# Attention in chunks of 64 tokens with a mid-chunk state, y in 64x32 tiles, and a weight fold in plain fp32

### What does this kernel compute?

```
# B=4, H=8, S=768, D=48
for t in range(S):
    cur = einsum('bhd,bhe->bhde', u * k[t], v[t])
    y[t] = einsum('bhd,bhde->bhe', r[t], state + cur)
    state = w[t][..., None] * state + einsum('bhd,bhe->bhde', k[t], v[t])
x = y as (3072, 384)
h = (x @ w1) * (x @ w2) @ w3           # d_ff 1024
x = h @ w_out                          # 384
h = x @ w_in                           # d_ff 2048
out = (h * clip(h + 3, 0, 6) / 6) @ w_out2
```

### What was edited?

Each half of 64 tokens becomes a chunk of its own. The product across the halves, the tree's level 64, the matrix A and ACT's three copies into it are gone. Instead each round forms the k v products of both halves, a state in the middle (`mid`), its decayed copy (`dec`) and the new state. y is formed from blocks of 64 tokens: AS, `mid` and the state enter in matmuls on 64x32 tiles of the array, in two turns. The diagonal is put in by a predicated copy after the last mask. The fold is one plain fp32 product instead of three fp32r ones. The loads at the start are reordered, X and W come whole with their padding (no clears), PE, DVE and POOL set-up shrinks, the w12 remainder moves from POOL to DVE, the slots go from 9 to 8 with new weights, and the down product of the first layer lags by two blocks instead of one.

```diff
-SLOTS = 9
+SLOTS = 8
+LAG = 2
+BUFS = LAG + 1
-FF1_WEIGHT = (1.9, 3.2, 2.7, 3.6, 3.0, 1.2, 1.8, 4.2, 2.8)
+FF1_WEIGHT = (2.9, 3.4, 3.2, 3.4, 2.4, 1.2, 3.3, 5.0)
-FOLD_EARLY = 0.12
+FOLD_EARLY = 0.17
...
-    def pe_across(pe, X):
-        for q in range(Q):
-            for o in range(2):
-                rows = slice(*HEAD[o])
-                last = nc.tensor.matmul(HB[0:HALF, o, q * HALF:(q + 1) * HALF], X[rows, 1, q, 0:HALF],
-                                        X[rows, 0, q, HALF:T], start=True, stop=True)
-        last.then_inc(pe_L, 1)
...
+    def pe_state(pe, n):
         for q in range(Q):
+            bb, p = divmod(q, PAIRS)
+            for half in range(2 if n < KEPT else 1):
+                rows = slice(*ROWS[half])
+                for o in range(2):
+                    last = nc.tensor.matmul(HB[o * HALF:(o + 1) * HALF, half, q * HALF:(q + 1) * HALF],
+                                            kGT[rows, q, o * HALF:(o + 1) * HALF], nv[rows, :, bb, 2 * p + o, :],
+                                            start=True, stop=True)
+        last.then_inc(pe_S, 1)
...
+    def pe_y(pe, n, g):
+        dst = (PT[:, :], HB[:, 0, :])
+        sources = [(1, mid[:])] + ([(0, state[:, g])] if n >= NG else [])
+        for bb in range(GB):
+            for half, source in sources:
+                for p in range(PAIRS):
+                    q, at = bb * PAIRS + p, 2 * T + half * HALF
+                    nc.tensor.matmul(dst[bb][p * HD:(p + 1) * HD, at:at + HALF], source[:, q, HD:2 * HD],
+                                     X[n % 2][:, 0, q, half * HALF:(half + 1) * HALF],
+                                     start=(half == 1), stop=False, skip_group_check=True)
+        for turn in range(2):
+            if turn:
+                pe.wait_ge(pe_turn, n + 1)
+            for half, source in sources:
+                for bb in range(GB):
+                    o = (bb + turn) % 2
+                    rows = slice(*HEAD[o])
+                    for p in range(PAIRS):
+                        q, at = bb * PAIRS + p, o * T + half * HALF
+                        nc.tensor.matmul(dst[bb][p * HD:(p + 1) * HD, at:at + HALF], source[rows, q, 0:HD],
+                                         X[n % 2][rows, 0, q, half * HALF:(half + 1) * HALF],
+                                         start=False, stop=False, skip_group_check=True)
             for o in range(2):
...
+                for plane in range(2):
+                    for bb in range(GB):
+                        half = (bb + turn) % 2
+                        rows = slice(*ROWS[half])
+                        for p in range(PAIRS):
+                            q, at = bb * PAIRS + p, (2 if plane else o) * T + half * HALF
+                            last = nc.tensor.matmul(dst[bb][p * HD:(p + 1) * HD, at:at + HALF],
+                                                    nv[rows, plane, bb, 2 * p + o, :], AS[rows, o * Q + q, :],
+                                                    start=False, stop=True, skip_group_check=True)
+            last.then_inc(pe_Y if turn else pe_turn, 1)
...
-            for half in range(2):
-                rows = slice(*ROWS[half])
-                act.wait_ge(dve_p, 2 * n + 2)
-                nc.scalar.activation(A[rows, :, half * HALF:(half + 1) * HALF], AS[rows, :, :], ACT.Copy).then_inc(act_E, 1)
-            act.wait_ge(pe_L, 3 * n + 3)
-            nc.scalar.activation(A[0:HALF, :, HALF:T], HB[0:HALF].rearrange("s o (q t) -> s (o q) t", t=HALF),
-                                 ACT.Copy).then_inc(act_C, 1)
...
+        def middle_state():
+            e.wait_ge(pe_S, n + 1)
+            if n < NG:
+                nc.vector.tensor_copy(mid[:], halves(0)).then_inc(dve_mid, 1)
+            else:
+                e.wait_ge(pool_dec, n + 1 - NG)
+                nc.vector.tensor_tensor(mid[:], halves(0), dec[:], ALU.add).then_inc(dve_mid, 1)
+            if n < KEPT:
+                e.wait_ge(dve_mid, n + 1)
+                ln.inc(nc.vector.tensor_tensor(dec[:], mid[:], by_block(1), ALU.mult))
...
         def new_state():
+            e.wait_ge(pe_Y, n + 1)
+            ln.wait()
+            nc.vector.tensor_tensor(state[:, g], halves(1), dec[:], ALU.add).then_inc(dve_st, 1)
...
-            update(n, 64).then_inc(dve_up, 1)
...
     def pe_fold(pe, todo):
-        for it, i in todo:
+        for it, jt in todo:
...
-            last = nc.tensor.matmul(acc[it % KD][:, 0:DM], lhs, (woh1, woh1, wol1)[part][:, jt, :],
-                                    start=(i == 0), stop=(i == 3 * KF - 1))
+            last = nc.tensor.matmul(acc[it % KD][:, 0:DM], w3[it][:, jt, :], wo_sb[:, jt, :],
+                                    start=(jt == 0), stop=(jt == KF - 1))
...
-        nc.vector.memset(W[:], 1.0).then_inc(dve_pad, 1)
-        for t in range(2):
-            nc.vector.memset(X[t][:], 0.0).then_inc(dve_pad, 1)
         nc.vector.memset(AS[:], 0.0).then_inc(setup_dve, 1)
-        nc.vector.memset(A[HALF:P, :, 0:HALF], 0.0).then_inc(setup_dve, 1)
-        nc.vector.memset(state[:], 0.0).then_inc(setup_dve, 1)
```

More of the change, by code:

```diff
@@ L43, in ff1_order @@
         out += [("a", f, i) for i in range(UP // 2)] + [("b", f, i) for i in range(UP // 2)]
-        if f >= 1:
-            out += [("d", f - 1, i) for i in range(DOWN)]
-    return out
+        if f >= LAG:
+            out += [("d", f - LAG, i) for i in range(DOWN)]
+    return out
+LAG = 2
+BUFS = LAG + 1
 FF1 = ff1_order()
-LAST_DOWN = [("d", KF - 1, i) for i in range(DOWN)]
-FF1_WEIGHT = (1.9, 3.2, 2.7, 3.6, 3.0, 1.2, 1.8, 4.2, 2.8)
-FOLD_WEIGHT = (1.9, 3.2, 2.7, 3.6, 3.0, 1.2, 1.8, 4.2, 2.8)
+LAST_DOWN = [("d", f, i) for f in range(KF - LAG, KF) for i in range(DOWN)]
+TILE = [("before",) + x for x in LAST_DOWN] + [("now",) + x for x in FF1]
+FF1_WEIGHT = (2.9, 3.4, 3.2, 3.4, 2.4, 1.2, 3.3, 5.0)
+FOLD_WEIGHT = (2.9, 2.5, 2.0, 2.0, 1.4, 0.8, 3.0, 4.0)
 def place(slot, weight):
@@ L61, in place @@
     return (turn + sum(weight[:piece]) / sum(weight)) / NG
[L64 to L75, removed]
-FOLD_EARLY = 0.12
+FOLD = [(it, jt) for it in range(KF) for jt in range(KF)]
+FOLD_EARLY = 0.17
 def fold_part(low, high):
@@ L90, in ff1_slice, with ff1_closes @@
 def ff1_slice(slot):
-    low, high = (int(len(FF1) * place(x, FF1_WEIGHT) + 0.5) for x in (slot, slot + 1))
-    return FF1[low:high]
+    low, high = (int(len(TILE) * place(x, FF1_WEIGHT) + 0.5) for x in (slot, slot + 1))
+    return TILE[low:high]
 def ff1_ends(slot, kind):
-    return [f for k, f, i in ff1_slice(slot) if k == kind and i == UP // 2 - 1]
+    return [f for when, k, f, i in ff1_slice(slot) if when == "now" and k == kind and i == UP // 2 - 1]
+def ff1_closes(slot):
+    return any(x == ("before", "d", KF - 1, DOWN - 1) for x in ff1_slice(slot))
 def program(nc, rkT, wT, rk, vp, u, w12, w3T, wo, w_in, w_out2, out):
@@ L151, in program @@
     TC = room("TC", [P, NQ // 8], FP32)
-    T128 = room("T128", [P, Q], FP32)
     AS = room("AS", [P, 2 * Q, HALF], FP32)
-    A = room("A", [P, 2 * Q, T], FP32)
-    state = room("state", [P, B, PAIRS, 2 * D], FP32)
+    kGT = room("kGT", [P, Q, P], FP32)
+    state = room("state", [P, NG, Q, 2 * HD], FP32)
+    mid = room("mid", [P, Q, 2 * HD], FP32)
+    dec = room("dec", [P, Q, 2 * HD], FP32)
     nrk = room("nrk", [P, 2, 2, GB, PAIRS * D], FP32)
@@ L163, in program @@
     assert cursor[0] <= nc.sbuf_usable_end, cursor[0]
[L165 to L174, removed]
+    size_w3 = KF * P * 4
+    w3 = [room(f"w3_{it}", [P, KF, P], FP32, y2_at + it * size_w3 if it < KF - 1 else a_at) for it in range(KF)]
+    wo_sb = room("wo_sb", [P, KF, DM], FP32, x_at[1])
+    assert y2_at + (KF - 1) * size_w3 <= x_at[1] and x_at[1] + KF * DM * 4 <= x_at[0]
     size_in = KD * FF2 * 4
@@ L240, in program @@
     pool_link = sem("pool_link")
-    pool_ruk, pool_lo, pool_w12, pool_dec = (
-        sem("pool_" + x) for x in ("ruk", "lo", "w12", "dec"))
+    pool_ruk, pool_lo, pool_dec = (
+        sem("pool_" + x) for x in ("ruk", "lo", "dec"))
     HEAD = ((0, D), (HALF, HALF + D))
@@ L343, in pe_round @@
             pe_blocks(pe)
+        elif slot == 3:
+            pe.wait_ge(dve_up, n + 1)
+            pe.wait_ge(dve_p, 2 * n + 2)
+            pe_keys(pe, n)
         elif slot == 4:
-            pe.wait_ge(dve_X64, n + 1)
-            pe.wait_ge(dve_p, 2 * n + 2)
-            pe_across(pe, X[n % 2])
+            pe.wait_ge(act_K, 2 * (n + 1))
+            pe.wait_ge(v_in, 16 * (n + 1))
+            pe_state(pe, n)
         elif slot == 5:
[L349 to L363, removed]
-                for q in range(Q):
-                    bb, p = divmod(q, PAIRS)
-                    for o in range(2):
[L367 to L370, removed]
+            pe.wait_ge(dve_mid, n + 1)
+            pe.wait_ge(dve_dg, n + 1)
+            pe_y(pe, n, g)
     def inner(tile, size):
@@ L391, in copies @@
         act.wait_ge(dve_u, 2 * n + want)
[L392 to L395, removed]
+        if want == 2:
```

(93 more changed lines are left out.)

277 lines of the change are left out of this document (123 added, 154 removed).

### What did one profiled run look like?

How to read it: one execution, slowest core, us unless ns; L and a number is a source line. 1 busy time by engine, 2 the same in 40 slices (tenths; PEclk the granted TensorE clock), 3 DMA queues, 4 the chain that set the end, 5 groups by cost and what they waited for, 6 DMA issues and landing times.

```text
span 935.7 us, 16319 instructions
## 1 busy us (share of the span) xinstructions
PE 876.4 (94%) x6912; PEld 753.3 (81%) x6912; DVE 568.9 (61%) x673; ACT 329.0 (35%) x500; POOL 168.9 (18%) x102
## 2 busy tenths in 40 slices
PE   2686899999999999999999999999999999999998
PEld 2576787787877778778788898999989999999997
DVE  8989978879878778887724553333343343333333
ACT  3244242342341433333333552332333332332323
POOL 4655323333242143241210000000000000000000
PEclk9787899999999999999999999999999999999999
DMA  8742403314214033130040300000000000000000
GB/s 244 225 140 80 93 23 101 75 35 108 62 48 108 17 92 75 34 108 24 1 169 1 102 1 1 34 1 1 34 2 0 35 1 1 34 0 0 34 0 34
DMA packets 15266, 50.95 MB, mean 54 GB/s; under 512 B 1840, under 2 KB 7984, under 8 KB 13280
## 3 DMA queue, kind: packets, MB, share of 16 engines
q1 hardware_dynamic: 15136, 49.81, 18.6%
q0 software_dynamic: 64, 0.20, 0.1%
HBM read 45.29 MB, written 4.72 MB: 53 GB/s over the span
## 4 chain that ended last, share of the span: by engine, by line
PE 77%; DVE 14%; issue 5%; POOL 2%; DMA 1%; ACT 1%; SPq 0%; DVEq 0%; POOLq 0%; ACTq 0%
PE bank L870 21%; PE bank L631 17%; PE HB L890 11%; PE bank L643 7%; PE bank L890 5%; PE PT L890 5%; DVE T L461 4%; DVE X L457 3%; PE HB L300 2%; PE HB L309 1%; POOL abl L670 1%; DVE XR L537 1%; DVE ab L660 1%; DMA w3raw<-in_w3T 1%; PE HB L367 1%
## 5 line engine op out<-in xcount | busy, mean ns | idle before, releaser
L1092 DVE SCALAR_TENSOR_TENSOR graw<-gt,bank 128x512 f32<-128x512 f32 x95 | 65.3, 688 | 179.9 <-ACT gt L985 179.9
L985 ACT ACTIVATE gt<-bank 128x512 f32<-128x512 f32 x95 | 56.7, 597 | 188.4 <-PE bank L870 188.4
L457 DVE TENSOR_TENSOR X<-X,T 128x1024 f32<-128x1024 f32 x72 | 105.5, 1465 | 23.4 <-PE HB L309 22.6
L631 PE MATMUL bank<-xh,w12h 128*128 128x512 f32 x288 | 115.9, 403 | 4.0 <-DVE ab L660 4.0
L631 PE MATMUL bank<-xh,w12l 128*128 128x512 f32 x288 | 115.3, 400 | 0.0
L631 PE MATMUL bank<-xl,w12h 128*128 128x512 f32 x288 | 114.2, 396 | 0.0
L870 PE MATMUL bank<-zh,wil 128*128 128x512 f32 x288 | 114.0, 396 | 0.0
L870 PE MATMUL bank<-zl,wih 128*128 128x512 f32 x288 | 113.7, 395 | 0.0
L870 PE MATMUL bank<-zh,wih 128*128 128x512 f32 x288 | 111.9, 389 | 0.0
L1094 DVE TENSOR_TENSOR gl<-graw,gh 128x512 fp32r<-128x512 f32 x95 | 65.7, 692 | 66.3 <-ACT gh L989 66.3
L670 POOL TENSOR_TENSOR abl<-ab,abh 128x512 fp32r<-128x512 f32 x40 | 57.0, 1424 | 255.4 <-ACT abh L666 255.4
(11 more groups left out here) (129 smaller groups left out, 1700.8 us busy)
## 6 DMA issues: line engine op xcount, KB each, us to landing
X<-in_rkT SPq DMA_DIRECT2D x24, 384.0 KB, 6.8
nrk<-in_rk SPq DMA_DIRECT2D x12, 768.0 KB, 4.4
nv<-in_vp SPq DMA_DIRECT2D x12, 512.0 KB, 3.6
W<-in_wT SPq DMA_DIRECT2D x24, 192.0 KB, 3.5
out_y<-osb SPq DMA_DIRECT2D x24, 192.0 KB, 1.9
w3raw<-in_w3T SPq DMA_DIRECT2D x8, 512.0 KB, 8.0
w12raw<-in_w SPq DMA_DIRECT2D x3, 1024.0 KB, 9.4
wiraw<-in_w_in SPq DMA_DIRECT2D x1, 3072.0 KB, 10.4
```

What stands on the lines that cost most here:

```text
L457: return nc.vector.tensor_tensor(here, here, products(size), ALU.mult)
L631: last = nc.tensor.matmul((pa if kind == "a" else pb)[:, :], lhs, (xh, xl, xh)[part][par][:, kk, :], start=(i == 0), stop=(i == UP // 2 - 1))
L985: nc.scalar.activation(gt[:], hb[f % 2][:, :], ACT.Relu, bias=3.0).then_inc(act_t, 1)
L1092: nc.vector.scalar_tensor_tensor(graw[:], gt[:], 6.0, hb[f % 2][:, :], ALU.min, ALU.mult).then_inc(dve_g, 1)
```

### How long did it take before?

| | us |
|---|---|
| measured, median of 3 runs | 935.65 |
| the profiled execution, its span | 935.7 |
| PE busy / PE weight loads busy | 876.4 / 753.3 |
| DVE busy | 568.9 |
| ACT busy | 329.0 |
| POOL busy | 168.9 |
| PE waits for woh (ACT), at the first fold matmul | 18.2 in 2 waits |
| PE waits for XR (DVE) before the score blocks | 16.4 in 7 waits, 3.7 in 1 |

### Did it help?

Change in run time: -2.8%.

The changed kernel takes 910.97 us (median of 4 runs, 903.85 to 914.15) against 935.93 us: a ratio of 0.972 (95% interval 0.966 to 0.978). The profiled execution took 912.75 us, its span is 911.0 us. The later comparisons have their own runs of the kernel before beside them, 936.8 to 938.9 us, so each gives its ratio.

A forecast was written before the change was run, and what follows sets the result against it. It took PE to bound the kernel from about 120 us on, DVE only before that. From 935.65 us, 23 less for PE, 5 more for waits and 12 less at the start gave 905.65, say 905 us, range 884 to 923.

The forecast's parts named there:

- PE's saving: On PE beside the first layer: 2.3 us less a round from y and the product across, 23 us over ten rounds.
- the slow case: Short instructions on 64x32 tiles 40 ns apart: y 9 us a round, time about 955 us; slower overall had chance 0.09.
- The first layer's new waits: Beside the first layer, DVE stays a little below PE's new time per tile, so perhaps 5 us return as waits.
- The start: Before the first layer: loads not held back by DVE's clears and fewer splits, against dearer fold products, save 12 us.
- the vanished splits: At the start: the splits of w3 and w_out disappear, counted as part of the 12 us gain there.

### Why was the prediction right in sign and range, and where its steps missed?

**The main cause of the outcome.** The kernel became 25 us faster (935.93 to 910.97) in two places. The new start and fold alone, with the old attention, brought the kernel to 922.72 us; the new attention and dealing of work brought the rest. Beside the first layer, from that layer's first matmul to the second layer's first down product (called the middle here), PE has less to do for the attention: from start to start of its instructions y went from 45.9 to 30.1 us and the product across the halves from 10.8 us to nothing, of which 7.4 us of new idle time and some 4 us of other work were given back (2.2 us for more state products, and 2.0 us for the same number of first-layer matmuls, at half clock for 17.1 us instead of 10.2), so that this part is 15.4 us shorter. Ahead of it, in the start, there is the other gain: the first layer begins 9.3 us earlier, and the larger part of that is that POOL's subtractions no longer stretch DVE's operations: beside POOL these took 29.2 us more than their shortest times before, and 6.0 us more after. With 13 such subtractions put back into the changed kernel, and nothing else, it was 18.6 us, the first layer began at 111.9 us (112.1 before, 102.8 after), and the kernel took 920.84 us. That this comes so close to the 112.1 us is partly chance: the new start and fold with the old attention began the first layer at 97.6 us, so they save up to 14.5 us, of which POOL's subtractions explain some 9.

**PE's saving: right, with offsetting sizes.** The prediction counted 23 us less work for PE in the ten rounds (13 for y, 11.5 for the product across, less 1.5 for the state products), and the traces have 22.8 us (409.1 to 386.3 us of occupied time): 15.8 for y, 10.8 for the product across, less 2.2 for the state products and 1.6 for other work, which it had put at nothing. It took a batch's scores as one of two interleaved groups, which was right: y was 4.6 us a round, with 4.9 estimated. It took 16 ns an instruction for the new y, 3.6 us; a burst without a stop took 2.91 us for 224 instructions, from its first start to that of the next other matmul. That eight tiles at work make that pace is shown: with the two batches on the same half of the rows, four tiles at a time, the same burst took 3.69 us. Its sum for the slow case, instructions 40 ns apart, should read 960 us instead of 955 (935.65 + 36 - 12); the pace ruled that case out.

**The first layer's new waits: size low, cause wrong.** The prediction gave 5 us back to waits because DVE's total would come near PE's, about 60 of 68 us a tile of two rounds. DVE's busy time was 63.6 of 70.0 us: it rose by 0.5 us a round where a fall of 0.8 was forecast, as what DVE's operations lose beside POOL's went from 4.7 to 5.9 us a round (their time beyond the shortest of their kind). Idle time rose by 7.4 us, and that it came near the 5 is luck, since it is made up of other things: 11.1 us more are stops inside y, 3.7 us more are waits for DVE ahead of the score blocks, and 7.5 us of waits inside the first layer's own products are gone, with the longer lag and the new slot weights, which the prediction put at nothing.

The stops first: PE works through 448 short matmuls and weight loads in 2.9 us, a 16 KB instruction transfer begins in the midst, and PE stands for 1.2 to 1.7 us in seven rounds of ten, those in which the transfer lands inside the burst. With 14 long matmuls put between the two turns of y the stops were gone. That gave only 1.7 us of the middle back, since PE then waited for DVE: not for its total, as 2.6 us a round taken off before the middle state changed nothing (waits 14.9 and 14.8 us), but for the 24.4 us that DVE works nearly without a pause from the middle state to the second scaling of the scores. Leaving 1.7 us of work out of that stretch made it 0.8 us shorter and brought the kernel with the separated turns from 907.59 to 895.75 us; of the 12.2 us that the middle lost, 8.4 were idle time, and 3.7 came with fewer microseconds at half clock. Of the 24.4 us, 4.6 to 4.9 are lengthening beside POOL's operations, which no run took away.

The Trainium skill, "Runtime: NRT & Kernel Launch", section "Instruction fetch mechanics", says that instructions come in 16 KiB blocks of 256 and that the fetch is mostly hidden behind their issue. The transfers of 16,384 bytes agree; that they are hidden does not hold here, where matmuls 13 ns apart, each with its weight load, stood still for up to 1.7 us at the landing of a transfer, and the measurement decides.

**The start: 12 us predicted, 9.3 measured, the way of it not seen.** The prediction gave the gain to loads no longer held by DVE's clears and to the vanished splits. The first score blocks began at 24.2 us instead of 25.0, and at 23.0 to 25.7 us in the other kernels with the new loads, so no gain from the clears shows. The fold's first product began at 12.9 us instead of 17.8; what that is worth wasn't tried apart. The vanished splits were the right place, but the prediction did not see how they had cost time, and the larger gain came later: in the kernel before, DVE's 1.22 us operations took 2.2 to 3.4 us where a POOL subtraction overlapped them. The kernel before with only the new start and fold had DVE busy for 59.0 us in the 72 us before the first layer, against 78.8 us in 86, and began the first layer at 97.6 us; it took 922.72 us. The fold's dearer product did cost: PE's fold time went from 46.3 to 53.4 us. Leaving half of the fold out made the changed kernel 900.78 us and began the first layer 6.3 us earlier; another 6.2 us came out of the middle, 4.5 of them from fewer stops inside y.

The Trainium skill, "SBUF — State Buffer", section "Summary: rules for kernel authors", says that DVE with two SBUF inputs and GpSimd reading SBUF block each other, the second one until the first is done. The traces agree: with the subtractions put back, an update of X took 2.8 to 2.9 us beside a POOL subtraction of 2.66 us and 1.22 us without, and each such update ended 1.08 us after the end of a subtraction.

**The sum.** 905.65 us was forecast and 910.97 measured, 5.3 us more. In the profiled executions the middle gained 2.6 us less than its forecast of 18 and the start 2.7 us less than its forecast of 12. Neither difference is larger than what the same code varies by: with POOL's subtractions put back, the unchanged middle took 401.6 us instead of 406.6, and the kernel with long matmuls between the turns of y, whose start is that of the changed kernel, began the first layer at 99.5 us instead of 102.8. The sign, the range of 884 to 923 us and PE's saving held; the reasons for the waits and for the start's gain did not.

**What stays open.** How much of the start's gain belongs to w3's subtractions and how much to w12's wasn't tried apart, nor were the longer lag, the new slot weights and the removal of the product across the halves, whose 10.8 us are read from the traces alone. The four runs of the changed kernel spread more widely than those of the kernel before: 903.85 to 914.15 us, in the order of their mean granted clocks, 0.987, 0.981, 0.978 and 0.976. If all the lost clock fell on PE's work, the 0.011 between the first and the last would be 10.0 us of 911, an estimate, and 10.3 us lie between their times. In the profiled run the clock falls to half, 1.2 GHz, for 3.4 to 6.8 us at a time in the first 116 us, where PE alternates between work and waits, and three times after that, two of these (at 164.3 and 338.4 us) just as PE goes on after a stop inside y; what makes it fall was not separated.

### What carries over to other kernels?

Before moving elementwise work to an idle POOL, look at what DVE's operations beside it cost: the price stands in DVE's mean time of one, not in any wait. When work is packed into many short matmuls, count their instructions as well as their columns, and look for stops at the landing of an instruction transfer; long matmuls between bursts removed them here. And when one engine's total is near the limit, find the stretch in which it hardly pauses between two hand-overs to the engine that waits: here work taken from elsewhere left the waits as they were. Before comparing parts of two traces by a few microseconds, compare the time that each part spent at half clock.

### What did the runs show of the hardware?

- Bursts of 224 short plain fp32 matmul instructions (128 on 64x32 tiles, 64 on 48x32, 32 on 128x32), with eight tiles at work in the two turns, ran at 13 ns an instruction (2.91 us), with four tiles at 16.5 ns (3.69 us).
- A burst of 448 matmul and weight-load instructions ran into a stop of 1.2 to 1.7 us in seven rounds of ten, each beginning within 0.3 us of the landing of a 16 KB instruction transfer inside the burst; at the slower pace of four tiles the stops were 0.7 to 1.2 us, and with 3 us of long matmuls in between there were none.
- DVE operations with two inputs in SBUF took 2.2 to 3.4 us instead of 1.22 us beside a POOL operation; tree products of 0.2 and 0.4 us took up to 2.4 and 2.6 us. The predicated copies of score blocks out of PSUM did not grow: the two that lay wholly beside POOL subtractions before took 1.29 and 1.31 us, and 1.28 to 1.31 us is what they took without. The predicated copy of the bonus, with its inputs in SBUF, took 2.13 us instead of 1.30 the one time that it lay beside them.
- A plain fp32 128x384 product cost PE 834 ns in the fold (two instructions of 417 ns), three fp32r ones 724 ns (3 x 241), both partly at half clock (means over the whole fold).
